# The taps' store and the band's load, issued by ScalarE instead of SyncE

### What does this kernel compute?

```python
def _attn_ref(x, weight):                  # x: 4 x 4224 x 192, weight: 8 heads x 7 taps
    w = weight - np.max(weight, axis=-1, keepdims=True)
    w = np.exp(w)
    w = w / (np.sum(w, axis=-1, keepdims=True) + 1e-09)
    x_pad = np.concatenate([np.zeros((B, K - 1, D)), x], axis=1)
    idx = np.arange(S)[:, None] + np.arange(K)[None, :]
    x_unf = x_pad[:, idx, :].reshape(B, S, K, H, group)
    return np.einsum('hk,bskhg->bshg', w, x_unf).reshape(B, S, D)

def _moe_ref(x, U, V, w_ch1, w_ch2):
    h = x.transpose(0, 2, 1) @ U @ V
    u = x + h.transpose(0, 2, 1)
    return u + np.maximum(u @ w_ch1, 0.0) @ w_ch2

def _moe2_ref(x, w_ch1, w_ch2):
    u = x + np.real(np.fft.fft(np.fft.fft(x, axis=1), axis=2))
    mu, var = np.mean(u, -1, keepdims=True), np.var(u, -1, keepdims=True)
    un = (u - mu) / np.sqrt(var + 1e-06)
    return u + np.maximum(un @ w_ch1, 0.0) @ w_ch2

# the result is _moe2_ref(_moe_ref(_attn_ref(x, weight), ...), ...)
```

### What does the change do?

SyncE no longer waits for the taps between the first and the second piece of x. ScalarE waits for them instead, right behind the Exp of the softmax, stores them, waits for that store and loads the band. Nothing else is changed, and TensorE still waits for the band.

```diff
@@ SyncE
             first_rows(0)
-            e.wait_ge(taps_set, 1)
-            e.dma_start(taps.rearrange("(o h) q -> o (h q)", o=1), tap_row[:].rearrange("p h q -> p (h q)")).then_inc(taps_out, 16)
-            e.wait_ge(taps_out, 16)
-            e.dma_start(band[:], bass.AP(taps.tensor, 0, [[1, 128], [QW, H], [1, CT]])).then_inc(band_in, 16)
             first_rows(1)
             e.dma_start(u_raw[:], U).then_inc(ld_u, 16)
             first_rows(2)
@@ ScalarE
             e.wait_ge(cwc, 2)
             e.activation(cw[:], cw[:], ACT.Exp).then_inc(cw_ready, 1)
+            e.wait_ge(taps_set, 1)
+            e.dma_start(taps.rearrange("(o h) q -> o (h q)", o=1), tap_row[:].rearrange("p h q -> p (h q)")).then_inc(taps_out, 16)
+            e.wait_ge(taps_out, 16)
+            e.dma_start(band[:], bass.AP(taps.tensor, 0, [[1, 128], [QW, H], [1, CT]])).then_inc(band_in, 16)
+
             def v_high(n):
```

### What does the profiler show before the change?

One profiled execution on the slowest core, in us unless ns is written; L12 is line 12 of the kernel. 1 busy time (PEld: TensorE's weight loads), 2 busy tenths in 40 slices (PEclk: granted clock), 3 DMA queues, 4 the chain that ended last, 5 costly groups with the idle time before them and its releaser, 6 DMA issues.

```text
span 1224.6 us, 23150 instructions
## 1 busy us (share of the span) xinstructions
PE 1200.6 (98%) x8140; PEld 1179.0 (96%) x8140; DVE 797.8 (65%) x2194; ACT 659.4 (54%) x1735; POOL 422.4 (34%) x541
## 2 busy tenths in 40 slices
PE   6899999999999999999999999999999999999998
PEld 5799999999999999999999999999999999999998
DVE  4555565777666587655557777765656777766654
ACT  5355544444476666444555655644444666565554
POOL 0133342343344354333333355421213344533331
PEclk9899999999999999999999999999999999999999
DMA  8857432233445442223323323221222322322220
GB/s 288 261 168 213 155 125 74 93 117 119 142 146 174 133 138 79 81 91 122 124 76 115 103 94 104 73 89 59 91 71 83 95 91 92 102 87 88 88 69 31
DMA packets 85948, 139.16 MB, mean 114 GB/s; under 512 B 11256, under 2 KB 53859, under 8 KB 85788
## 3 DMA queue, kind: packets, MB, share of 16 engines
q1 hardware_dynamic: 78216, 118.67, 30.5%
q0 software_dynamic: 7616, 18.99, 4.8%
HBM read 81.37 MB, written 59.03 MB: 115 GB/s over the span
## 4 chain that ended last, share of the span: by engine, by line
PE 94%; DMA 2%; DVE 1%; POOL 1%; SPq 1%; ACT 1%; issue 0%; ACTq 0%; POOLq 0%
PE bank L809 20%; PE bank L810 9%; PE bank L790 8%; PE bank L797 7%; PE bank L798 7%; PE bank L794 7%; PE bank L791 7%; PE bank L869 5%; PE bank L813 4%; PE bank L905 4%; PE bank L843 2%; PE bank L928 2%; PE bank L812 2%; PE bank L889 2%; PE bank L926 1%; PE bank L851 1%
## 5 line engine op out<-in xcount | busy, mean ns | idle before, releaser
L1189 DVE SCALAR_TENSOR_TENSOR ht<-bank,ht 128x384 fp32r<-128x384 f32 x528 | 293.8, 556 | 358.0 <-ACT ht L1000 354.0
L1000 ACT ACTIVATE ht<-bank 128x384 fp32r<-128x384 f32 x528 | 259.2, 491 | 487.4 <-PE bank L798 486.9
L809 PE MATMUL bank<-w,ht 128*128 128x384 f32 x1320 | 419.3, 367 | 0.5 <-DVE ub L1197 0.2
L810 PE MATMUL bank<-w,ht 128*128 128x192 f32 x1320 | 330.4, 250 | 0.0
L1436 POOL TENSOR_TENSOR ub<-ub,tmp 128x576 f32<-128x576 f32 x87 | 124.5, 1430 | 438.6 <-DVE ub L1197 298.3
L809 PEld LDWEIGHTS bank<-w,ht 128*128 128x128 f32 x1320 | 248.5, 188 | 3.7 <-issue 2.7
L810 PEld LDWEIGHTS bank<-w,ht 128*128 128x128 f32 x1320 | 251.8, 191 | 0.0
L790 PE MATMUL bank<-uth,w1h 128*128 128x384 f32 x528 | 188.8, 358 | 0.0
L797 PE MATMUL bank<-uts,w1s 128*128 128x384 f32 x528 | 178.8, 339 | 0.6 <-DVE uts L1222 0.6
L794 PE MATMUL bank<-utl,w1h 128*128 128x384 f32 x528 | 178.6, 338 | 0.5 <-DVE utl L1214 0.5
L791 PE MATMUL bank<-uth,w1l 128*128 128x384 f32 x528 | 178.4, 338 | 0.0
(11 more groups left out here) (121 smaller groups left out, 2016.6 us busy)
## 6 DMA issues: line engine op xcount, KB each, us to landing
ub<-x_two SPq DMA_DIRECT2D x44, 288.0 KB, 3.0
mix<-mixed SPq DMA_DIRECT2D x44, 288.0 KB, 3.3
out<-ub SPq DMA_DIRECT2D x43, 288.0 KB, 2.2
xin<-in_x SPq DMA_DIRECT2D x12, 864.0 KB, 6.9
x_conv<-xin SPq DMA_DIRECT2D x12, 756.0 KB
f1t<-f_copy SPq DMA_DIRECT2D x44, 198.0 KB, 2.4
vch<-v_split SPq DMA_DIRECT2D x42, 192.0 KB, 2.6
mixed<-rowk SPq DMA_DIRECT2D x88, 74.2 KB
```

Source lines behind the costliest of these rows:

```text
L809: e.matmul(dn[t][:, 0:2 * D], hh, w2[ph][:, m, :], start=(m == 0), stop=False)
L810: mm = e.matmul(dn[t][:, 0:D], hl, w2[ph][:, m, 0:D], start=False, stop=False)
L1000: e.activation(hth[q % 4], up[q % 3][:, 0:TOK], ACT.Relu).then_inc(act_h, 1)
L1189: e.scalar_tensor_tensor(htl[q % 4], up[q % 3][:, 0:TOK], 0.0, hth[q % 4].bitcast(F32), ALU.max, ALU.subtract).then_inc(dve_l, 1)
```

### How long did it take before?

| | |
|---|---|
| median of 3 runs | 1225.4 us (1224.91 to 1226.44) |
| the profiled execution, time and span | 1226.46 us, 1224.6 us |
| TensorE matmuls busy over the span | 1200.6 us (98%) |
| VectorE, ScalarE, GpSimd busy | 65%, 54%, 34% |
| granted TensorE clock, mean | 0.997 of full speed |
| first matmul of the program | 9.81 us after the start |
| first matmul of the first block (L790) | 39.42 us |
| TensorE busy in 0 to 10, 10 to 20, 20 to 30, 30 to 40 us | 0.19, 9.81, 9.39, 4.21 us |

### What did the forecast say?

The start was taken as bound by the chain of taps' store, band's load and convolution, not by TensorE's peak. Terms 1.5 + 4 - 1.3, about +4 us, gave 1229.5 us, range 1224.0 to 1236.0.

### What happened to the run time?

The kernel now needs 0.99% more time.

| | before | after |
|---|---|---|
| median | 1225.34 us (1224.91 to 1226.44, 4 runs) | 1237.64 us (1237.0 to 1237.96, 4 runs) |
| ratio to before | | 1.0099 (95% interval 1.0083 to 1.0115) |
| profiled execution, span | 1224.6 us | 1235.7 us |
| taps' store, issue to landing | 2.00 us | 4.25 us |
| band's load, issue to landing | 4.14 us | 14.58 us |

The account below looks back on a forecast made before the run.

Parts of the forecast that it names:

- What bounds the start: First 40 us: taps' store (2.00 us), band's load (4.14 us), then convolution's matmuls at 9.81 us; a band shift shifts the end.
- The direction and its ground: No link of the chain removed, taps and band share with some 4 MB of loads; slower by over 0.2%, chance 0.65.
- The taps' store: Small store of the taps at the start, sharing the DMA engines with the loads: 1 to 2 us more.
- The band's share: Band's load of 488 KB in short rows, sharing the DMA engines with the loads: 3 to 5 us more.
- What is given back: Loads use the idle 2 us, shortening the queue ahead of the convolved x's last store: 1 to 1.5 us less.
- The other side: ScalarE's queue gets its share at once, band within 0.5 us of before, earlier loads' gain stays: 1224.2 us, at most 1222.5.

### Why was the prediction wrong, and by how much?

The main cause of the slowdown of 12.3 us is the band's load. It took 14.58 us instead of 4.14, because its 1,024 packets of 488 bytes went in turns with SyncE's packets, most of them long, one for one. From 12 to 16 us the trace counts 339 packets of the band's queue and 346 of the other's, and the bytes were 0.17 MB to 0.92. What stands behind the first matmul was shifted, nearly by the same amount.

**What bounds the start, right.** The prediction said that the taps' store and the band's load form the chain to the first matmul, that the second piece of x is not on it, and that a shift of the band is a shift of the end. The first matmul moved by 12.70 us, the first block by 12.32, the median by 12.3. That a shift of the band is a shift of the end holds for a large one only: with the second piece asked for between the taps' store and the band's load, all by SyncE, the band landed 1.2 us later, the first block began at 39.23 us instead of 39.42, and the kernel took 1225.7 us. With the second piece moved ahead of the taps' store, all issued by SyncE, the kernel took 1226.97 us, no faster than before.

**The direction and its ground, right.** The prediction said that the change removes no link and lets the loads compete with the taps and the band. ScalarE as such costs nothing: with ScalarE issuing both and all later loads held until the band had landed, the two took 1.79 and 3.80 us, against 2.00 and 4.14 us.

**The taps' store, nearly right.** The prediction put it at 1 to 2 us more, and it measured 2.25 us more (4.25 against 2.00). The second piece of x ahead of it is all of that: asked for ahead of the store, with all other loads behind it, it made the store take 4.29 us with ScalarE issuing and 4.23 us with SyncE.

**The band's share, the step that failed.** The prediction put the band at "3 to 5 us more"; it was 10.44 us more. That is the term of the sum that was mis-sized: +4 was taken, and with the measured terms the sum at the first block is 2.25 + 10.44 - 0.38 = 12.3 us. The text had a warning in hand, "an estimate of 10 us at 400 GB/s" for x and U, with V to follow, but no rule for how the two queues share. What the band gets is an equal share of packets, and its 1,024 packets are 64 for each of 16 DMA engines, while the loads of V and w1 bring rows of 3 to 4.6 KB. So it drags on until the other queue is nearly empty. Four runs show this from different sides:

- With V and w1 held until the band had landed, the kernel took 1229.5 us, and 955 of the band's packets went from 12 to 14 us instead of 197.
- With V and w1 in rows of 512 bytes, the same bytes in the same order, it took 1232.51 us, and the band 9.40 us.
- With the band widened to 128 packets of 7.5 KB, twice the bytes, it took 1231.83 us, and the band 8.78 us. The same wide band changed nothing in the kernel before (1226.28 us, ratio 0.9999).
- With ScalarE still issuing store and load, but SyncE waiting for the stored taps before it asked for the second piece of x, so that only the end of the first piece was in flight when the band was asked for, the band still took 14.49 us and the kernel 1234.24 us. The loads that came after it did most of the harm, not a backlog before it.

**What is given back, about right in size, but not where the prediction put it.** The prediction took off 1 to 1.5 us, since the last store of the convolved x would find a shorter queue. That store did end earlier relative to the first matmul: the load that waits for it (`ub`) was asked for 11.17 us later than before, where the first matmul moved by 12.70. But the first block didn't wait for it. Between the band and the first block of the kernel after stands compute alone, and only 0.38 us came back there (12.70 less 12.32). The rest came back in the first blocks: the eleventh matmul of the line that opens the first block (L790 before, L786 after) began at 60.37 us before and 71.68 us after, a shift of 11.31. V's columns, which go out to HBM (`v_split`) and come back, went out only 11.20 us later than before and were there in time, while the kernel before waits 0.55 us for them ahead of 55.90 us. First the timeline of the kernel before, then that of the kernel after:

```profile
34.18 0.34 SPq L657 DMA_DIRECT2D ub<-x_conv  x1
...
40.98 0.45 SPq L698 DMA_DIRECT2D v_split<-vmid  x1
```

```profile
45.35 0.34 SPq L653 DMA_DIRECT2D ub<-x_conv  x1
...
52.18 0.44 SPq L694 DMA_DIRECT2D v_split<-vmid  x1
```

What 0.55 us of waiting leaves of the difference was not found. That the time of the loads counts shows the other way round too: held until the band had landed, the first block began 1.63 us later, at 41.05 us, though the first matmul came 0.54 us earlier.

The spans of the two profiled executions differ by 11.1 us, and by the medians of the later rounds the loss is 11.5 to 11.7 us. So the agreement of the medians' 12.3 us with the first block's 12.32 is in part luck: the profiled execution of the kernel before took 1226.46 us, 1.1 above its median. By these figures 0.4 to 1.6 us of the first matmul's 12.70 came back.

**The other side.** A time of 1224.2 us was given for the case that ScalarE's queue "gets its share at once". It gets its share, but of packets, and the band landed 12.7 us later, so nothing of that case happened. For the "at most 1222.5" beside it no working is given, and it lies below the range's own lower end of 1224.0.

**What stays open.** Before its first packet the band waited 3.6 us in the kernel after (issued at 7.89 us, the first packet at 11.5), against 1.1 us where ScalarE was alone; that is 2.5 of the 10.4 us. In the wait SyncE's queue moved 1.51 MB in 274 packets. With x in rows of 768 bytes the band waited 4.3 us, in which 1.43 MB went in 1,774 packets, and where SyncE waited for the stored taps 2.6 us, with 0.39 MB in 57. So the wait isn't a fixed number of the other queue's packets; the two waits behind a full queue agree in bytes. That would fit engines that first finish what they have taken up already, which is argued and not shown. By it a backlog does cost something, 1.0 us (3.6 less 2.6) to 2.5 us here.

### What carries over to other kernels?

A small transfer on which the kernel waits, moved to a second queue, doesn't overtake bulk loads: on these runs it paid one packet of the other queue, however long, for each of its own, so count its packets per DMA engine and the size of the rows that will stand beside them. Keep the bulk loads behind it in the one queue (the program order of before did just that), or hold them until it has landed (1227.63 us here), or give it few long packets (which gave back 5.8 of the 12.3 us). And before moving a load earlier, ask which wait ends last: here an earlier second piece of x was worth nothing by itself.

### What did the runs show of the hardware?

- Two queues got equal numbers of packets whatever their size: 204 to 197 and 142 to 142 (mostly rows of 3 to 6 KB of SyncE's against 488 bytes of ScalarE's), 65 to 71 (3 to 6 KB against 7.5 KB), 536 to 530 (512 bytes against 488). Packets of 4 bytes are counted in.
- While the band's short packets took turns with long ones, the DMA engines stayed busy but moved 299 GB/s (12 to 14 us) and 245 GB/s (14 to 16 us), against 419 to 425 GB/s with nearly only long packets (4.5 to 10.5 us). So the loads themselves went slower too.
- The same band took 3.80 us issued by ScalarE with nothing beside it, and 4.14 us issued by SyncE with x behind it. By the Trainium skill, DMA: Bandwidth & Descriptors, section Issuing engines are not separate DMA queues, all issuing engines end on the same 16 DMA engines and a second one saves only issuing time. The runs agree that the engines are shared: SyncE's and ScalarE's packets went in turns, 204 to 197 from 12 to 14 us, and in this kernel the sharing is most of the 12.3 us lost.
- A band of 128 packets with 0.96 MB took as long as one of 1,024 packets with 0.49 MB when alone in its queue, 4.13 and 4.14 us.
